# An expert's weighted output written over its accumulator bank in a fused delta-rule and mixture-of-experts kernel

**Profile.** One profiled execution on the slowest core, in us unless ns is written; L12 is line 12 of the kernel. 1 busy time (PEld: TensorE's weight loads), 2 busy tenths in 40 slices (PEclk: granted clock), 3 DMA queues, 4 the chain that ended last, 5 costly groups with the idle time before them and its releaser, 6 DMA issues.

```text
span 1282.7 us, 29396 instructions
## 1 busy us (share of the span) xinstructions
PE 1245.8 (97%) x12045; PEld 1030.2 (80%) x12045; DVE 710.0 (55%) x1150; ACT 515.0 (40%) x882; POOL 577.9 (45%) x624
## 2 busy tenths in 40 slices
PE   5899999999999999999999999999999999999997
PEld 4678788777888878888877888888888888898886
DVE  8965755567565464655755656422464455625442
ACT  2424432354323543235432344333443345635442
POOL 2376333954349443594436924344454143323222
PEclk8899999999999999999999999999999999999998
DMA  7175225624265332553326333336355225534411
GB/s 243 37 199 190 75 76 148 202 88 83 72 165 183 98 80 83 155 186 102 74 82 157 95 109 74 98 108 204 108 105 158 85 58 195 165 130 139 141 34 31
DMA packets 69313, 154.40 MB, mean 120 GB/s; under 512 B 12305, under 2 KB 28600, under 8 KB 67784
## 3 DMA queue, kind: packets, MB, share of 16 engines
q1 hardware_dynamic: 63688, 140.12, 37.0%
q0 software_dynamic: 4352, 10.45, 2.5%
q10 hardware_dynamic: 1152, 2.10, 0.6%
HBM read 139.59 MB, written 11.28 MB: 118 GB/s over the span
## 4 chain that ended last, share of the span: by engine, by line
PE 60%; DVE 1%; issue 1%; ACT 0%; DMA 0%; POOL 0%; POOLq 0%; SPq 0%; DVEq 0%; ACTq 0%
PE bank L1695 8%; PE bank L1349 6%; PE bank L1351 6%; PE bank L1350 6%; PE bank L1336 6%; PE bank L1337 6%; PE bank L1338 6%; PE bank L1710 3%; PE bank L1711 3%; PE bank L1717 3%; PE bank L1703 2%; PE bank L1304 1%; PE bank L1263 1%; PE bank L1689 1%; PE bank L1287 1%
## 5 line engine op out<-in xcount | busy, mean ns | idle before, releaser
L477 POOL TENSOR_TENSOR wsl<-raw,wsh 128x768 fp32r<-128x768 f32 x133 | 245.3, 1845 | 397.7 <-ACT wsh L607 394.6
L898 DVE SCALAR_TENSOR_TENSOR hl<-bank,hh 128x512 fp32r<-128x512 f32 x192 | 132.5, 690 | 377.5 <-ACT hh L611 376.5
L611 ACT ACTIVATE hh<-bank 128x512 fp32r<-128x512 f32 x192 | 114.8, 598 | 535.5 <-PE bank L1338 535.4
L1349 PE MATMUL bank<-hh,wsh 128*128 128x512 f32 x576 | 236.4, 410 | 2.3 <-DVE acc L928 1.4
L1336 PE MATMUL bank<-xhl,wsh 128*128 128x512 f32 x576 | 224.4, 390 | 1.4 <-DMA xhl<-xhl 1.1
L1351 PE MATMUL bank<-hl,wsh 128*128 128x512 f32 x576 | 225.2, 391 | 0.0
L1350 PE MATMUL bank<-hh,wsl 128*128 128x512 f32 x576 | 224.9, 391 | 0.0
L1338 PE MATMUL bank<-xhl,wsl 128*128 128x512 f32 x576 | 224.1, 389 | 0.0
L1337 PE MATMUL bank<-xhl,wsh 128*128 128x512 f32 x576 | 224.1, 389 | 0.0
L607 ACT ACTIVATE wsh<-raw 128x768 fp32r<-128x768 f32 x192 | 160.7, 838 | 2.2 <-DMA raw<-in_w_soft 2.0
L1349 PEld LDWEIGHTS bank<-hh,wsh 128*128 128x128 f32 x576 | 108.1, 188 | 29.0 <-issue 4.1
(11 more groups left out here) (210 smaller groups left out, 1883.9 us busy)
## 6 DMA issues: line engine op xcount, KB each, us to landing
raw<-in_w_soft SPq DMA_DIRECT2D x192, 384.0 KB, 3.1
rawT<-in_w_top SPq DMA_DIRECT2D x64, 384.0 KB, 6.0
QP<-in_q SPq DMA_DIRECT2D x12, 512.0 KB, 7.1
pb<-p_scratch SPq DMA_DIRECT2D x24, 256.0 KB, 3.8
kT<-in_k SPq DMA_DIRECT2D x5, 1024.0 KB, 6.3
vN<-in_vn SPq DMA_DIRECT2D x6, 768.0 KB, 6.0
kN<-in_kn SPq DMA_DIRECT2D x6, 768.0 KB, 5.8
sq<-in_ks SPq DMA_DIRECT2D x5, 768.0 KB, 4.9
```

What stands on the lines that cost most here:

```text
L477: nc.gpsimd.tensor_tensor(wsl[:, n % WB, :], raw[:, n % RB, :], f32(wsh[:, n % WB, :]), ALU.subtract).then_inc(wlp_ok, 1)
L611: nc.scalar.activation(hh[:, n % 2, :], ps_h[n % 2][:, :], ACT.Relu).then_inc(hi_ok, 1)
L898: nc.vector.scalar_tensor_tensor(out=hl[:, n % 2, :], in0=ps_h[n % 2][:, :], scalar=0.0, in1=f32(hh[:, n % 2, :]), op0=ALU.max, op1=ALU.su ...
L1349: nc.tensor.matmul(o, wsh[:, w, cols], hh[:, n % 2, :], start=(f == 0), stop=False)
```

**Starting point.**

- time, median of 3 runs: 1285.34 us (1282.31 to 1285.44)
- profiled execution, its own time: 1284.44 us
- its span: 1282.7 us
- TensorE matmuls busy: 1245.8 us, 97%
- VectorE busy: 710.0 us, 55%
- ScalarE busy: 515.0 us, 40%
- GpSimd busy: 577.9 us, 45%

**Reference program.**

```python
def _moe_ref(x, domain_probs, w1, w2):      # x: 3072 x 384, w1: 4 x 384 x 1024
    p = domain_probs / (domain_probs.sum(-1, keepdims=True) + 1e-09)
    out = np.zeros((N, D), dtype=np.float32)
    for e in range(E):
        h = np.maximum(x @ w1[e], 0.0)
        out += p[:, e:e + 1] * (h @ w2[e])
    return out

def reference(**kwargs):
    attn_out = _attn_ref(**attn_kwargs)
    x = attn_out.transpose(0, 2, 1, 3).reshape(B * S, H * D)
    x = _moe_ref(x=x, **moe_kwargs)
    return _moe2_ref(x=x, **moe2_kwargs)
```

**Modification.** A later expert's product is written over the bank that it was read from, and the add reads that bank in place of `tmp`. The bank is free for the next expert only when its add is done, so TensorE waits for the semaphore of the add (`sum_ok`, or `x2_ok` for a tile's last expert) and not for that of the product; after a tile's first expert, whose product still goes to `acc`, it waits for the product as before. VectorE's waits of the second drain for two transfers out of `tmp` go, since the drain no longer writes there. The transposes of the last tile's sums wait for `x2_ok` in place of `dr_ok`.

```diff
--- before.py
+++ after.py
@@ -232,6 +232,14 @@
     def low_done(n):
         mine = low_by_vector(n)
         return (wld_ok if mine else wlp_ok), sum(low_by_vector(i) == mine for i in range(n + 1))
+
+    def summed(i, kk):
+        t, e = divmod(i, E1)
+        if e == 0:
+            return dr_ok, KM * i + kk + 1
+        if e == E1 - 1:
+            return x2_ok, KM * t + kk + 1
+        return sum_ok, KM * ((E1 - 2) * t + e - 1) + kk + 1
 
     def in_order(c):
         return FIRST_ORDER if c == 0 else range(VN)
@@ -912,9 +920,6 @@
             dve.wait_ge(pb_in[i % 2], 16 * (i // 2 + 1))
             if e == 0 and t >= 2:
                 dve.wait_ge(r_lg, SUB * (t - 1))
-            if i == 1:
-                dve.wait_ge(fill_out, 16)
-                dve.wait_ge(xs_zero, 16 * (1 + SUB))
             if e == 1 and t:
                 dve.wait_ge(x2_ok, KM * t)
             if e > 1:
@@ -924,7 +929,7 @@
                     dve.wait_ge(y_mm, (KM - 1) * i + kk + 1)
                 else:
                     dve.wait_ge(s2, NF * (i + 1))
-                dst = acc[:, t % 2, kk, :] if e == 0 else tmp[:, kk, :]
+                dst = ps_yt[kk][:, :] if e else acc[:, t % 2, kk, :]
                 nc.vector.tensor_tensor(dst, ps_yt[kk][:, :], pb[:, i % 2, :], ALU.mult).then_inc(dr_ok, 1)
             for kk in range(KM):
                 if e:
@@ -932,7 +937,7 @@
                 if e > 1:
                     dve.wait_ge(sum_ok, KM * ((E1 - 2) * t + e - 2) + kk + 1)
                 if e:
-                    nc.vector.tensor_tensor(acc[:, t % 2, kk, :], acc[:, t % 2, kk, :], tmp[:, kk, :],
+                    nc.vector.tensor_tensor(acc[:, t % 2, kk, :], acc[:, t % 2, kk, :], ps_yt[kk][:, :],
                                             ALU.add).then_inc(x2_ok if e == E1 - 1 else sum_ok, 1)
 
         def probabilities():
@@ -1344,7 +1349,7 @@
             pe.wait_ge(lo_ok, n + 1)
             for kk in range(KM):
                 if f == 0 and i:
-                    pe.wait_ge(dr_ok, KM * (i - 1) + kk + 1)
+                    pe.wait_ge(*summed(i - 1, kk))
                 cols, o = slice(DM + kk * P, DM + kk * P + P), ps_yt[kk][:, :]
                 nc.tensor.matmul(o, wsh[:, w, cols], hh[:, n % 2, :], start=(f == 0), stop=False)
                 nc.tensor.matmul(o, wsl[:, w, cols], hh[:, n % 2, :], start=False, stop=False)
@@ -1477,7 +1482,7 @@
 
         def beside_first(place):
             if place == "up 1 begun":
-                pe.wait_ge(dr_ok, KM * NT * E1)
+                pe.wait_ge(x2_ok, KM * NT)
                 logits(NT - 1)
                 route_rows(NT - 1, 0)
             if place == "up 1 done":
```

**Forecast.** The prediction took TensorE to bound the soft-expert stage, counted VectorE's saving of about 12 us as nothing, and added 7.7 us of TensorE waits to 1285.3 us: 1293.0 us, range 1287.0 to 1299.0.

**Effect.** New time over old: 1.0039, so close to no change.

The changed kernel took 1291.0 us, median of 10 runs (1287.48 to 1293.92), beside 1285.39 us for the kernel before (10 runs, 1282.31 to 1288.96). The ratio is 1.0039, 95% interval 1.0026 to 1.0053: slower by 5.6 us. The profiled execution took 1290.66 us, its span is 1288.9 us.

A forecast was written before the change was run, and what follows sets the result against it.

The forecast's parts named there:

- TensorE bounds the stage: Soft-expert stage: TensorE runs nearly without a gap, so about 12 us saved on VectorE's 54 adds is worth nothing.
- Seven drains end late enough for the first add to hold TensorE: Soft-expert drains: waits for the first add cost 0.96, 1.76, 0.3, 1.2, 1.1, 1.3 and 1.0 us; other drains lose nothing.
- From the start of an add to the start of the matmul that it releases: Release of a bank to TensorE: 0.80 us, measured from a product's start and taken the same for an add.
- The sum of the waits is 7.7 us: Soft-expert stage: TensorE's added waits for the first add, over all late drains, come to 7.7 us.
- The forecast of 1293.0 us: Whole kernel: 1285.3 us before plus 7.7 us of added TensorE waits; slower was given 0.77.
- Adds that read the bank may stay slow beside GpSimd, 1303 us: Drains beside GpSimd: three adds still take 2.72 us or more, about 10 us more are lost; no chance of its own.
- VectorE reaches the late drains a microsecond earlier, 1287 us: Late drains: quicker adds and freed on-chip port shrink the added waits to 2 us or less; no chance of its own.

**Why the kernel got slower, and where the prediction was right.**

The kernel became 5.6 us slower because TensorE, which bounds the soft-expert stage, waits for the add before it may use a bank again: its wait ahead of an expert's first product into a bank went from 2.3 to 7.9 us, all of it now for the add. The waits come after the drains, VectorE's products and adds that empty the three accumulator banks when an expert is done. Two runs show the cause. With the product left in on-chip memory and only the release moved from the product to the add, the kernel was 1.39% slower (interval 0.95 to 1.83%). With the whole change kept but the six drains that came late put ahead of the work that delayed them, TensorE's waits for the add fell from 7.9 to 0.3 us and the kernel took 0.9981 of the time before (interval 0.9960 to 1.0001), instead of 1.0039. The last two ratios come from two sets of runs, with 1290.47 and 1285.39 us for the kernel before.

What the prediction said, step by step:

- TensorE bounds the stage, so VectorE's saving is worth nothing there: right for this change. The adds fell from 905 to 678 ns each, 12.3 us in all, and the kernel lost 5.6 us.
- Seven drains end late enough for the first add to hold TensorE: right, drain by drain. The terms as forecast were 0.3, 0.96, 1.2, 1.1, 1.3, 1.76 and 1.0 us (7.6 as rounded here); added were 0.25, 0.81, 1.16, 0.98, 1.12, 1.79 (2.71 less the 0.92 that was there before) and 0.82 us.
- From the start of an add to the start of the matmul that it releases, 0.80 us, as for a product: 0.81 and 0.82 us in the two drains shown.
- The sum of the waits is 7.7 us: somewhat too large; the terms came to 6.9 us. Six of the seven were reckoned 0.05 to 0.2 us too long, since VectorE came to its adds up to 0.23 us earlier against TensorE than before (0.17 us in the drain at 230.82 us).
- The forecast of 1293.0 us adds this sum to the time before and nothing else, and here it was incomplete. In the profile TensorE also lost 1.6 us to the clock behind the 2.71 us wait (nine matmul starts over 3.65 us, where nine at 0.227 us take 2.04 us), and got back 1.4 us at a drain that came earlier and 1.7 us of waits for the attention's state. 6.9 + 1.6 - 1.4 - 1.7 = 5.4 us; the stage is 5.7 us longer (from the first product to the last drain, 945.0 us for 939.3). That these terms nearly cancel, so that the forecast came within 2 us, is luck. How much of the last two the change brings each time is open. The 1.4 us is not owed to the bank being written over: it was gone as well with only the release moved, and in the kernel before with only the six drains moved.
- Adds that read the bank may stay slow beside GpSimd, 1303 us: they did not; the slowest took 689 ns, where the slowest with two on-chip inputs took 2341 ns. That price is real, though: with the release moved and the adds left on on-chip memory the kernel was some 18 us slower than before, with the changed adds 5.6 us. In its profile the stage is 19.6 us longer than before, and about 12 us of that are seen as waits for the add.
- VectorE reaches the late drains a microsecond earlier, 1287 us: the drains came at most about 0.2 us earlier against TensorE.

The order of work on VectorE decides whether the change loses or gains, and the quick adds are what lets the drains go first: with the old adds and the same order TensorE waited 4.8 us for weights split too late, and the kernel was 0.33% slower (interval 0.14 to 0.51%), not equal to the one before.

**What to carry to other kernels.**

Dropping a copy in favour of a buffer that the bottleneck engine wants back lengthens the buffer's hold; compare the moment of the new release with the moment at which that engine asks for the buffer, occurrence by occurrence in the timeline, and count only the late ones. Then look at what stands ahead of the late ones in the releasing engine's order: moving the release ahead of work that has slack can be worth more than the copy. A change that saves time on an engine off the path may still pay by letting its work be ordered otherwise; here that turned a loss of 0.39% into a tie with the kernel before (0.9981, interval 0.9960 to 1.0001).

**What the runs showed of the hardware.**

An add with both inputs in on-chip memory took 677 to 2341 ns, and the long ones, 0.84 us and more, overlapped a weight split or a step of the triangular inverse on GpSimd; with one input in an accumulator bank it took 665 to 689 ns, beside the same work. The Trainium skill, SBUF — State Buffer, section "Who interferes with whom", says that a VectorE instruction with two inputs in SBUF, the on-chip memory, contends with a GpSimd instruction that reads SBUF, and that one with at most one SBUF input, outside VectorE's 2-port modes, does not. By that rule the changed adds lose the contention, and the trace agrees: 905 ns on average before, 678 ns after. GpSimd pays as well: the same step of the inverse took 0.95 us beside adds with two on-chip inputs and 0.59 us beside adds that read a bank.

Writing a product over the bank that it is read from cost 690 ns on average, against 681 ns into on-chip memory.

TensorE's clock did not answer to a wait's length alone. In the changed kernel, after a wait of 2.71 us, the granted clock averaged 0.72 and 0.71 over the next two stretches of 3 us, some of it at the lower level of 1.2 GHz with matmuls 0.43 us apart. With only the release moved, a wait of 2.78 us at the same drain was followed by a granted clock of 1.00, and so was one of 2.69 us at 316.83 us, while one of 2.53 us to 479.69 us was followed by 0.69 on average from 480 to 490 us.
